# A chunked recurrence before dense layers: a finer first solve, half-row transposes and another split of the DMA issues

**Trace summary.** One profiled execution on the slowest core, in us unless ns is written; L12 is line 12 of the kernel. 1 busy time (PEld: TensorE's weight loads), 2 busy tenths in 40 slices (PEclk: granted clock), 3 DMA queues, 4 the chain that ended last, 5 costly groups with the idle time before them and its releaser, 6 DMA issues.

```text
span 1034.5 us, 29780 instructions
## 1 busy us (share of the span) xinstructions
PE 953.1 (92%) x12330; PEld 803.8 (78%) x12330; DVE 512.3 (50%) x705; ACT 390.0 (38%) x719; POOL 450.6 (44%) x629
## 2 busy tenths in 40 slices
PE   5647999999988888998999999999999999999998
PEld 4536878888876677776888888888888888888887
DVE  7896776677643542895243324332433243234321
ACT  2114555555554554563233323331333133324321
POOL 4585595959587960332133123321332233123311
PEclk9886999999998999999999999999999999999999
DMA  6764667675645541561000100010001000100000
GB/s 103 117 115 69 137 104 146 104 142 100 135 85 114 113 83 29 170 182 39 1 27 1 31 1 26 0 30 0 25 0 30 0 25 0 30 0 26 1 0 26
DMA packets 242915, 61.27 MB, mean 59 GB/s; under 512 B 223728, under 2 KB 238832, under 8 KB 242800
## 3 DMA queue, kind: packets, MB, share of 16 engines
q1 hardware_dynamic: 147760, 44.86, 19.5%
q10 hardware_dynamic: 95040, 14.76, 8.8%
HBM read 44.89 MB, written 14.68 MB: 58 GB/s over the span
## 4 chain that ended last, share of the span: by engine, by line
PE 60%; SPq 17%; DVE 6%; issue 6%; POOL 4%; DMA 3%; ACT 2%; ACTq 2%; DVEq 0%; POOLq 0%
PE ring L1225 22%; PE acc L1225 17%; PE ring L1235 8%; SPq L266 8%; PE acc L1291 4%; PE ring L1267 3%; SPq L349 3%; SPq L304 2%; SPq L363 2%; POOL sysX L455 2%; ACTq L269 2%; POOL prod L451 1%; PE single L488 1%; PE pair L685 1%; DVE xsum L934 1%
## 5 line engine op out<-in xcount | busy, mean ns | idle before, releaser
L1413 POOL TENSOR_TENSOR hid_lo<-sq,hid_hi 128x512 fp32r<-128x512 f32 x132 | 173.9, 1318 | 444.3 <-ACT hid_hi L1352 444.3
L451 POOL TENSOR_TENSOR prod<-sysX 128x220 f32<-128x220 f32 (+14 forms) x191 | 98.2, 514 | 70.2 <-DMA sysX<-systems 51.1
L1464 DVE TENSOR_SCALAR clip<-ring 128x512 f32<-128x512 f32 x96 | 66.1, 689 | 116.8 <-PE ring L1235 113.9
L455 POOL TENSOR_TENSOR sysX<-sysX,prod 128x220 f32<-128x220 f32 (+14 forms) x191 | 111.9, 586 | 15.0
L1352 ACT CAST hid_hi<-sq 128x512 fp32r<-128x512 f32 x132 | 82.0, 621 | 95.4 <-DVE sq L1470 73.6
L1376 ACT ACTIVATE sq<-clip 128x512 f32<-128x512 f32 x96 | 60.7, 632 | 131.5 <-DVE clip L1464 129.7
L1470 DVE SCALAR_TENSOR_TENSOR sq<-clip,sq 128x512 f32<-128x512 f32 x96 | 70.7, 736 | 60.1 <-ACT sq L1376 60.1
L1495 DVE TENSOR_TENSOR sq<-ring,clip 128x512 f32<-128x512 f32 x36 | 24.9, 692 | 120.3 <-PE ring L1235 98.0
L1225 PE MATMUL acc<-hid_hi,wout_hi 128*128 128x512 f32 x192 | 75.9, 395 | 4.8 <-POOL hid_lo L1413 4.5
L1398 ACT COPY clip<-ring 128x512 f32<-128x512 f32 x36 | 21.2, 589 | 153.6 <-PE ring L1235 153.6
L1225 PE MATMUL ring<-x_hi,win_hi 128*128 128x512 f32 x192 | 75.0, 390 | 0.8 <-DVE settled L1567 0.8
(11 more groups left out here) (167 smaller groups left out, 2162.1 us busy)
## 6 DMA issues: line engine op xcount, KB each, us to landing
nat_r<-in_r_dram SPq DMA_DIRECT2D x96, 40.0 KB, 2.9
nat_k<-in_k_dram ACTq DMA_DIRECT2D x48, 80.0 KB, 3.1
vz<-in_v_dram SPq DMA_DIRECT2D x96, 40.0 KB
xT<-yT SPq DMA_DIRECT2D x96, 40.0 KB
out_dram<-res SPq DMA_DIRECT2D x24, 160.0 KB, 1.8
inverses_T<-sysX SPq DMA_DIRECT2D x7, 512.0 KB, 4.2
nat_w<-in_w_dram ACTq DMA_DIRECT2D x44, 80.0 KB
nat_a<-in_a_dram ACTq DMA_DIRECT2D x44, 80.0 KB, 3.3
```

The lines of the kernel that those rows point to most:

```text
L451: g_.tensor_tensor(some, X[:, 0:j, j:j + 1].to_broadcast([P, j, rest]), X[:, j:j + 1, j + 1:BLK].to_broadcast([P, j, rest]), ALU.mult)\
L455: g_.tensor_tensor(X[:, 0:j, j + 1:BLK], X[:, 0:j, j + 1:BLK], some, ALU.add)\
L1413: nc.gpsimd.tensor_tensor(hid[at % HB][1][:, :], sq[at % 2][:, :], f32(hid[at % HB][0][:, :]), ALU.subtract)\
L1464: nc.vector.tensor_scalar(clip[f % 2][:, :], ring[(f + 2) % 4][:, :], -1.0, None, ALU.max).then_inc(clipped, 1)
```

**Old kernel.**

| What | Value |
| --- | --- |
| device time, median of 3 (lowest, highest) | 1037.78 us (1036.75, 1042.0) |
| span of the profiled execution | 1034.5 us |
| busy in the span: PE, DVE, ACT, POOL | 953.1, 512.3, 390.0, 450.6 us |
| the chain that ended last: PE, SP queue | 60%, 17% of the span |
| busy share of the 16 DMA engines, 160 to 345 us | 0.61 |
| elementwise solve on POOL: product (L451), sum (L455) | 98.2 us, 111.9 us, 191 steps |
| of the solve on DVE, 0 to 90 us (L934, L938) | 8.8 + 9.1 us, 19 steps |
| issue of an 80 KB load on the ScalarE queue (L269), where the chain passes it | 0.65 to 0.73 us |
| scaled k on POOL (L416), 0 to 160 us | 1603 ns each, one a group |

**Task.**

```python
def _attn_ref(r, k, v, w, a, b) -> np.ndarray:
    B, H, S, D = r.shape                      # 4, 8, 768, 40
    state = np.zeros((B, H, D, D), dtype=np.float32)
    y = np.zeros_like(r)
    for t in range(S):
        kt, vt, rt = (k[:, :, t], v[:, :, t], r[:, :, t])
        wt, at, bt = (w[:, :, t], a[:, :, t], b[:, :, t])
        y[:, :, t] = np.einsum('bhd,bhde->bhe', rt, state)
        Sa = np.einsum('bhde,bhe->bhd', state, at)
        state_decay = state * wt[:, :, None, :] - np.einsum('bhd,bhe->bhde', Sa, bt)
        state = state_decay + np.einsum('bhd,bhe->bhde', vt, kt)
    return y.astype(np.float32)

# then x = y as (3072, 320); moe: h = x @ w_in (320x2048), a gate of h, @ w_out;
# moe2: max(x @ w1, x @ w2, x @ w3) (320x768 each) @ w_out
```

**Modification.** The first two units hold two groups each (before: two and four), and their systems are solved in diagonal blocks of 16 instead of 32: the four 16-blocks of a group lie on the 128 partitions, and two new stages join each pair on TensorE (fp: the coupling times the one inverse; qf: times the other), with a small transpose (flip) and a copy on VectorE. The solve steps that VectorE ran are gone. The other units hold four groups. Transposes of a whole 128-row tile become two, one for each half of the rows, into separate PSUM banks; all eight banks are now used as four pairs. A group's y is stored in two transfers instead of four, and the DRAM copy of y is laid out by time chunk, so a block of x is loaded in eight transfers instead of four. r and v are first copied inside DRAM, four groups at a time, sorted by head parity (relay); a group's tile is then loaded in two transfers of 80 KB each instead of four of 40 KB. The loads of k move from the ScalarE queue to the sync queue, the scaled k (kn) from GpSimd to VectorE, and the order tables are new. The core of the diff:

```diff
-UNITS = [(0, 2), (2, 4), (6, 4), (10, 4), (14, 4), (18, 4), (22, 2)]
+UNITS = [(0, 2), (2, 2), (4, 4), (8, 4), (12, 4), (16, 4), (20, 4)]
+FINE = 2
+SUB = BLK // 2
...
 def load_x(sp, x, xT, n, loaded):
     for k, rows, parts in ((0, slice(0, P), slice(0, P)), (1, slice(P, 2 * P), slice(0, P)),
                            (2, slice(2 * P, DM), slice(0, W)), (2, slice(2 * P, DM), slice(W, P))):
-        src = xT[rows, :].rearrange("d (b s) -> d b s", b=B)[:, :, bass.ds(n * C, C)]
-        sp.dma_start(x[parts, k, :].rearrange("p (b t) -> p b t", b=B), src).then_inc(loaded, 16)
-
-
-def attention(nc, signals, w, a, b, k, r, v, xT, sysd, xtd, unsafe, early, y_stored, x, x1, w_in, win):
+        for half in range(C // CH):
+            src = xT[rows, bass.ds(n * TOK + half * (B * CH), B * CH)]
+            dst = x[parts, k, :].rearrange("p (b c t) -> p b c t", b=B, t=CH)[:, :, half, :]
+            sp.dma_start(dst, src.rearrange("d (b t) -> d b t", b=B)).then_inc(loaded, 16)
...
-            "PE": [("g", 0), ("p", 0), ("gs", 0), ("qt", 0), ("a", 9), ("w", 11), ("z", 0), ("dn", 10), ("ys", 0),
-                   ("k", 1), ("vz", 0), ("yt", 0), ("n", 9), ("st", -1), ("rr", 0), ("r", 2), ("b", 10), ("ak", 1),
-                   ("xy", 0)],
-            "ACT": [("load a0", 9), ("load w0", 11), ("rates", 2), ("load k0", 2), ("load b1", 10), ("r", 1),
-                    ("b", 9), ("p", 0), ("gs", 0), ("load b0", 10), ("qt", 0), ("load k1", 3), ("z", 0), ("w", 11),
-                    ("k", 1), ("vz", 0), ("load w1", 12), ("st", -1), ("dense", 0), ("inverse", 0), ("load a1", 10)],
-            "DVE": [("ak", 0), ("inverse", 0), ("x", -1), ("y", -1), ("scan", 10), ("a", 9), ("dense", 0), ("bk", 0),
-                    ("dn", 10), ("n", 9), ("bn", 10), ("rr", 0)],
-            "POOL": [("kn", 1), ("step", 0), ("step", 0), ("step", 0), ("stTc", -1), ("step", 0), ("total", -1),
-                     ("step", 0), ("step", 0), ("step", 0), ("step", 0), ("step", 0)],
-            "SP": [("load v1", 1), ("load v0", 1), ("system", 8), ("load r0", 2), ("solved", 1), ("load r1", 2),
-                   ("dense", -1), ("unit", 8), ("y", -1), ("inverse", 1)],
+            "PE": [("fp", 0), ("qf", 0), ("g", 0), ("p", 0), ("gs", 0), ("qt", 0), ("a", 9), ("w", 11), ("z", 0),
+                   ("dn", 10), ("k", 1), ("vz", 0), ("ys", 0), ("n", 9), ("yt", 0), ("rr", 0), ("st", -1), ("ak", 1),
+                   ("r", 2), ("xy", 0), ("b", 10)],
+            "ACT": [("fp", 0), ("rates", 2), ("b", 9), ("p", 0), ("load w1", 12), ("gs", 0), ("r", -5), ("qt", 0),
+                    ("load b0", 10), ("w", 11), ("z", 0), ("load b1", 10), ("k", 1), ("vz", 0), ("inverse", 0),
+                    ("load a0", 10), ("load w0", 12), ("st", -1), ("load a1", 11), ("dense", 0), ("r", 2)],
+            "DVE": [("flip", 0), ("kn", 1), ("qf", 0), ("inverse", 0), ("x", -1), ("y", -1), ("scan", 10),
+                    ("dense", 0), ("bk", 1), ("a", 9), ("dn", 10), ("n", 9), ("rr", 0), ("bn", 10), ("ak", 1)],
+            "POOL": [("step", 0), ("step", 0), ("step", 0), ("total", -1), ("step", 0), ("stTc", -1), ("step", 0),
+                     ("step", 0), ("step", 0), ("step", 0), ("step", 0)],
+            "SP": [("load v1", 1), ("load v0", 1), ("system", 8), ("solved", 1), ("load k1", 2), ("load k0", 2),
+                   ("unit", 8), ("load r0", 2), ("load r1", 2), ("dense", -1), ("inverse", 1), ("y", -1),
+                   ("relay", 6)],
...
-            "SP": [("unit", 12), ("load r0", 13), ("load r1", 11), ("system", 11)],
+            "SP": [("load r1", 3), ("inverse", 14), ("relay", 2), ("system", 7), ("solved", 11), ("unit", 7),
+                   ("load k1", 8), ("load r0", 6), ("load k0", 8)],
         }
         START_LEN, FINISH_FROM = 20, 21
-        VECTOR_STEPS, VECTOR_FROM = 19, 10
-        FIRST_STEP = {0: 0, 1: 1177}
-        SOLVE_FROM, SOLVE_AT = [3, 3, 5, 5, 5, 5, 8], 8
+        HELD, LONG = 0, 7
+        FIRST_STEP = {0: 0, 1: 0}
+        SOLVE_FROM, SOLVE_AT = [3, 2, 6, 8, 5, 5, 5], 10
         OPENS = {"gs": "g", "xy": "ys"}
         MORE = {"yt": "ys"}
         READERS = {"xy": ("x", "y")}
-        BANK = {"g": 2, "p": 3, "qt": 3, "a": 1, "w": 4, "z": 0, "dn": 3, "ys": 1, "k": 2, "vz": 0, "n": 2, "st": 4,
-                "rr": 0, "r": 3, "b": 4, "ak": 2}
-        bank_of = {n: (pair + single)[at] for n, at in BANK.items()}
-        OUTS = {"qt": 2, "z": 2}
+        BANK = {"g": 2, "p": 3, "qt": 3, "a": 1, "w": 2, "z": 0, "dn": 3, "ys": 1, "k": 2, "vz": 0, "n": 2, "st": 3,
+                "rr": 0, "r": 3, "b": 0, "ak": 2, "fp": 2, "qf": 3}
...
-                src = drams[n][2 * (g % 2) + j, :, g // 2 * CH:(g // 2 + 1) * CH, :]
                 if n in ("r", "v"):
-                    for s in range(2):
-                        eng.dma_start(by_parity(n, g, j)[:, s], src.rearrange("(p s) t e -> s t p e", s=2)[s])\
-                            .then_inc(loaded[n][g % NATS[n]], 16)
+                    eng.wait_ge(relaid[n][g // 4 % 2], 32 * (g // 8 + 1))
+                    src = parity[n][2 * (g % 2) + j, :, :, g // 2 * CH:(g // 2 + 1) * CH, :]
+                    eng.dma_start(by_parity(n, g, j), src.rearrange("s p t e -> t (s p) e"))\
+                        .then_inc(loaded[n][g % NATS[n]], 16)
                 else:
+                    src = drams[n][2 * (g % 2) + j, :, g // 2 * CH:(g // 2 + 1) * CH, :]
                     eng.dma_start(natural(n, g)[rows(j)], src.rearrange("h t e -> t h e"))\
                         .then_inc(loaded[n][g % NATS[n]], 16)
 
             return stage
 
         def loads_of(n, g):
-            return (64 if n in ("r", "v") else 32) * (g // NATS[n] + 1)
+            return 32 * (g // NATS[n] + 1)
...
+            sp.wait_ge(zeroed, 1)
+            for u in range(FINE):
+                for q in range(2):
+                    sp.dma_start(xtd[u % 2, q, 0:2].rearrange("i j h m t -> (i j h) (m t)"),
+                                 sysX[0][rows(q, 32), :, :].rearrange("r m t -> r (m t)")).then_inc(blank, 16)
...
+                if u < FINE:
+                    sp.wait_ge(blank, 16 * 2 * FINE)
+                    for lane, src in fine_blocks(sysd, u):
+                        sp.dma_start(lane, src).then_inc(sys_loaded[u % 2], 16)
+                else:
+                    sp.dma_start(lanes(u), sysd[u % 2].rearrange("q i j h m t -> (q i j h) (m t)"))\
                         .then_inc(sys_loaded[u % 2], 16)
...
+            def relay(g):
+
+                if g % 4:
+                    return
+                steps = slice(g // 2 * CH * D, (g // 2 + 2) * CH * D)
+                for n in ("v", "r"):
+                    for s in range(2):
+                        sp.dma_start(parity[n].rearrange("b s p t e -> s b p (t e)")[s, :, :, steps],
+                                     drams[n].rearrange("b (p s) t e -> s b p (t e)", s=2)[s, :, :, steps])\
+                            .then_inc(relaid[n][g // 4 % 2], 16)
...
-                for j in range(2):
-                    n0 = (2 * (g % 2) + j) * S + g // 2 * CH
-                    for s in range(2):
-                        dst = xT.rearrange("(p s e) n -> s e p n", s=2, e=D)[s, :, :, n0:n0 + CH]
-                        sp.dma_start(dst, yT[rows(s, D), j, :, :]).then_inc(y_stored, 16)
+                n0 = g // 2 * (B * CH) + g % 2 * (2 * CH)
+                for s in range(2):
+                    dst = xT.rearrange("(p s e) n -> s e p n", s=2, e=D)[s, :, :, n0:n0 + 2 * CH]
+                    sp.dma_start(dst, yT[rows(s, D), :, :, :].rearrange("e p j t -> e p (j t)")).then_inc(y_stored, 16)
...
-            def kn_(g):
-                pool.wait_ge(out["dn"], g + 1)
-                wait_loaded(pool, "k", g)
-                ge(pool, done["xy"], g - LATE + 1)
-                twice = [x.unsqueeze(1).to_broadcast([P, 2, H, D])
-                         for x in (natural("k", g), recip(g).rearrange("t (h e) -> t h e", h=H))]
-                g_.tensor_tensor(kb[g % LATE][:, :, :, :, :].rearrange("t j p s e -> t j (p s) e")[:, :, :, 0:D],
-                                 *twice, ALU.mult).then_inc(kn_made, 1)
-
...
-            steps_left = [(u, i) for u in range(len(UNITS)) for i in range(BLK - 1) if u != 1 or i >= VECTOR_STEPS]
+            steps_left = [(u, i) for u in range(len(UNITS)) for i in range(block(u) - 1)]
...
                 for p in range(HP):
-                    last = nc.tensor.transpose(ps[:, 0, p * P:(p + 1) * P], x[:, p, :, :].rearrange("t s e -> t (s e)"),
-                                               ident[:, :])
+                    for j in range(2):
+                        last = nc.tensor.transpose(ps[:, j, p * CH:(p + 1) * CH],
+                                                   x[rows(j), p, :, :].rearrange("t s e -> t (s e)"),
+                                                   ident[rows(j), rows(j)])
                 last.then_inc(done[n], 1)
...
+            def of_block(j, q):
```

(109 more changed lines are left out.)

185 lines of the change are left out of this document (97 added, 88 removed), and 18 rows, old and new, of tables (FINISH, START).

**Forecast.** The sync queue's issuing, 13.6 us a group, was taken to bound the groups, with TensorE close behind. 1038 - 39 (fewer issues) - 15 (start) = 984, plus a few us of copy contention: 988 us, between 960 and 1018.

**After the run.** Slower: a run takes 4.4% more time than it did.

| Kernel | median us (lowest to highest, runs) | ratio to before, 95% interval |
| --- | --- | --- |
| before | 1038.1 (1036.75 to 1042.0, 4) | |
| changed | 1083.8 (1080.55 to 1086.87, 4) | 1.0437 [1.0407, 1.0466] |

The change makes the kernel 4.4% slower. The forecast was 988 us. The three stretches of the two profiled executions show where the 50.6 us between their spans (1034.5 and 1085.1) lie. "Start" ends where the first drain of y (the copy of a group's result out of PSUM) starts, "groups" is the time from the first drain to the last, and "dense" is the rest.

What follows compares the result with a forecast made beforehand.

Steps and rivals of the forecast that it cites:

- the 0.9 us a group that their issues take: Sync queue: issuing the re-sorting transfers of r and v adds 0.9 us to a group's 11.9 us of issues.
- 4 us of contention in all: Transfer engines: contention with the re-sorting copies may take a few us back, moving the sum from 984 to 988.
- the gains forecast for everything else: Groups and start: 39 us from fewer sync queue issues and some 15 us ahead of the first group.
- the step: Transfer engines, 0.61 busy already: contention with the re-sorting copies costs only a few us, 984 to 988.
- The strongest way to a slower kernel: Sync queue: an 80 KB issue costs in proportion to size, 17 us a group, about 1100 us; slower at all: 0.08.
- Fewer issues on the sync queue: Groups: 16 issues instead of 20 cut the queue's 13.6 us a group to 11.9; 23 x 1.7 = 39 us.
- TensorE close behind: Groups: TensorE, busy 168.4 of 185 us, is nearly the bound and must follow the queue's shorter pace.
- the next term: TensorE in the groups: whole-tile transposes become pairs on separate row halves, run side by side, so TensorE can follow.
- Half-row transposes: TensorE in the groups: pairs on separate row halves should run side by side, letting it follow; no separate us given.
- The start: Ahead of the first group: VectorE's 17.9 us second-unit solve goes, first solve shrinks from 30 steps to 14; some 15 us.

**Why the prediction was wrong.**

The forecast was 988 us and faster with a chance of 0.88. The kernel takes 1083.8 us, 4.4% slower than the 1038.1 before. The main cause is one stage, the copies of r and v inside DRAM, which the forecast priced at the 0.9 us a group that their issues take, and 4 us of contention in all. They cost 45.6 us: without them the kernel takes 1038.2 us (the heads of r and v then stay in the order of the inputs, for the same amount of work). Of the miss of 96 us, 42 are what the copies cost beyond those 4. The other 54 are the gains forecast for everything else, which did not come: the kernel without copies takes as long as the kernel before.

**How the copies cost that much.** r and v are copied together, four groups at a time, by four transfers of 320 KB. Each covers four batch entries times four heads, in runs of 20 KB, so its outermost dimension is 4. While they run, the sync queue's transfers keep 25.9% of the 16 transfer engines busy, about the share of four engines, and those of the ScalarE queue 0.5%. At the start the sync queue waits 14.2 us for the first copy before it can issue a load of r; with 16 rows it waits 6.0. Transfers on the other queue wait as well: a load of b, otherwise 3.5 us from issue to landing, took 16.0. The queue's issues stand too, four small stores 10.3 us instead of 2. TensorE idles for 9 us and then is granted half its clock for most of the next 10. Four intervals between two stores of y, 15 to 19 us without the copies, become 23 to 27 us. With the same four transfers and the same bytes, but both sides shaped as 16 rows (and other heads in the copy's places), the kernel takes 1043.7 us: 40.1 of the 45.6 us are the shape, 5.5 the bytes and the issues. In the profiled executions of the two, 19.5 us of it lie ahead of the first group's end (112.6 against 93.1) and 25.0 in the groups behind it (348.7 against 323.7). Copies that nobody reads, added to the kernel before, cost 61 us in the one shape and 14 in the other.

The shape is not the whole of it. With the same bytes in 16 transfers of 80 KB each time, which took 10 to 12 us to issue, the kernel took 1070.8 us with 16 pieces outermost and 1074.4 with 4 rows. There the burst of issues holds up the sync queue, while the ScalarE queue's transfers go on in both.

By the Trainium skill ("DMA: Bandwidth & Descriptors", section "Why a DMA increments its semaphore by 16 and not by 1") the outermost dimension of both sides decides on how many engines a transfer runs. By that rule, the shares agree: the sync queue's transfers used 0.26 of the 16 engines with four rows and 0.69 with sixteen.

**Where the step was wrong.** The forecast took the transfer engines' busy share, 0.61, as room for the copies. A busy share over 16 engines is a mean. It says nothing on a transfer that keeps to a few of them, and nothing on what lands behind it. The strongest way to a slower kernel was sought in the wrong place, in the price of an issue of 80 KB. That price does not grow with the size: the median issue of the 80 KB loads is 0.58 to 0.63 us on the sync queue, that of the 40 KB loads before 0.62.

**Fewer issues on the sync queue, forecast 39 us.** The reading that this queue set the pace before was right: in 200 us it waited 0.6. The saving on the queue was right too, 10.8 us for the 16 issues of the group read, against 11.0 forecast. (In part by luck: the six loads took less than the 0.9 us each of the forecast, the loads of the inverses more.) What was wrong is that the whole saving would reach the end. With four issues a group taken out of the kernel before (the heads of r and v then stay in the order of the inputs), the time falls by 8 us only (1030.2; ratio 0.9924 [0.9898, 0.995]), and the queue then waits over 48 of 200 us for VectorE and GpSimd. The chain of waits, 93% sync queue before, then has none of it among its larger parts: it passes TensorE's stages and, for over a fifth, GpSimd. Two stores of y fewer, alone, give nothing (1.0001 [0.9973, 1.0028]). The forecast had seen TensorE close behind, 168.4 of 185 us busy, and had relied on the next term to make room.

**Half-row transposes, forecast to let TensorE follow.** They do take busy time off it, 18.2 us in 240. The kernel without copies takes 1038.2 us with them and 1035.2 with whole rows. In a version that loads r and v by four transfers of 40 KB each straight from the inputs, with k back on the ScalarE queue, it is 1032.2 and 1034.7. The time saved becomes idle time and a lower granted clock (0.90 instead of 0.95). TensorE was busy and yet its busy time was not the bound. What bounds the groups instead, the chain of stages from engine to engine within a group, is read from the waits and not tested by a run of its own.

**The start, forecast 15 us.** Without the copies the first group is done 12.4 us earlier than before (91.5 against 103.9), so this term was nearly right. It is lost twice. With the copies the first group ends 8.7 us later than before. And what the 16-blocks save in the solve, the joining of the blocks costs in the first groups: five steps on three engines, one waiting for the other, 5.4 us in a group. With these stages left out, the version with direct loads of r and v and k on the ScalarE queue goes from 1032.2 to 1015.2 us. The forecast had counted the shorter solve and no price for the joining.

**What stays open.** Why the version without copies and with k on the sync queue (16 issues, 1038.2 us) is slower than the one with four-transfer loads and k on ScalarE's queue (18 issues, 1032.2) wasn't tried apart. How much of the joining's 17.0 us is the chain itself and how much is the clock that falls in its gaps (0.78 against 0.97) isn't separated either. The move of the scaled k from GpSimd to VectorE and the new order tables were not tried alone.

**What to carry to other kernels.**

A rearranging copy inside DRAM has to be judged by its shape before its bytes: look at the outermost dimension of both sides, for four rows in place of sixteen made six copies of 1280 KB cost 40 us more, and held transfers on both queues. When a queue is the bound, price a saving on it only up to the next bound, and ask what the other engines' chain within a group takes, not how busy they are. When a finer solve shortens one stage, count the stages that put its pieces together: if they alternate between engines, their latency can fall on every group that uses them.

**What the runs showed of the hardware.**

- Four transfers of 320 KB with an outermost dimension of 4, issued within 2.5 us, hold up transfers on both queues, and the issuing engines with them: a load of 80 KB on the other queue took 16.0 us instead of 3.5, and four stores of 32 KB took 10.27 us to issue. A mean DMA share of 0.40 can stand beside idle TensorE, VectorE and GpSimd.
- An issue does not cost more for moving more. Medians: 0.62 us for the 40 KB loads of r and v, 0.58 to 0.65 for loads of 80 KB, 0.58 to 0.64 for 320 KB inside DRAM; a store of y 0.38 us with 40 KB and with 80. Sixteen in a row are 10 to 12 us in which nothing else leaves that queue.
- With less work on TensorE at about the same pace the granted clock was lower: 225.1 us busy at 0.95 became 206.8 at 0.90, in kernels of 1034.7 and 1032.2 us, and 224.9 at 0.94 became 205.7 at 0.91 in kernels of 1035.2 and 1038.2 us.
